# Four-value sums made by adding DMAs, and the last pairs of norm work placed later, in an attention and two-MLP kernel on one Trainium2 core

## The chip, the cores and the metric

The kernel runs on one core of one Trainium2 chip. The time is device microseconds from launch to end. A profiled execution also has a span, from its first to its last instruction. The engines are TensorE (PE, with weight loads as PEld), VectorE (DVE), ScalarE (ACT), GpSimd (POOL) and SyncE (SP), which here only issues DMAs.

## The reference

Inputs are q, k, v of shape (4, 8, 576, 64): batch, head, token, channel. Attention is the sum of a local part and a coarse part, and its output goes through two MLPs.

```python
q_d, k_d, v_d = (t.reshape(B, H, S // 4, 4, D).mean(axis=3) for t in (q, k, v))
out_up = repeat(softmax(scale * q_d @ k_d.T) @ v_d, 4, axis=2)
scores = where(abs(i - j) < 4, scale * q @ k.T, -1e9)
out_local = softmax(scores) @ v
x = (out_up + out_local) as 2304 tokens x 512
# first MLP, d_ff 1536
xn = x / sqrt(mean(x * x) + 1e-6) * rms_g
g = xn @ w_gate;  y = (g * sigmoid(g) * (xn @ w_val)) @ w_out
# second MLP, d_ff 2048
out = maximum(y @ w_in, 0) ** 2 @ w_out2
```

## The kernel before

**Attention** is cut into four groups b of two batches and four heads. A group has 13 units: units 0 to 8 (local) are blocks of 64 queries against a window of 70 keys, units 9 to 12 (down) are the coarse attention of one pair of heads in one batch. The global unit number is g = 13 b + i, 52 in all. Every engine has its own queue, written out as a loop over g, with a lag: at step g PE does `qk(g)` (scores into one of three banks), `transposes(g-3)` and `values(g-4)`; DVE does `maxima(g)`, `subtract(g)` (local units), `sums(g-1)` with a reciprocal; POOL does `normalise(g-1)`, which PE's `transposes` wait for; ACT does `keep_output(g-5)`, `take_turned(g-3)`, `exponent(g)`. Nothing reorders these queues, so what stands first in a queue and waits holds all behind it.

**Other work is hung into these steps** by tables of unit numbers. `sum_four(b, n)` (DVE, L913) makes the sums of four of k and q that the down units need: n = 0, 2 are kd of the two head pairs, n = 1, 3 are qd. `load_vquad(b)` (SP, L396) brings v of a group once more as `vquad`, four consecutive tokens side by side, with four DMAs of 288 KB; `sum_values(b, n)` (DVE, L923) adds them into `vd` in three instructions at units 10, 11, 12. `vd` and `vquad` are single buffers, so SP waits for the sums of group b before it issues `load_vquad(b+1)`, and on SP's queue behind that stand the weights of the first MLP units (`load_w`) and the k, q and v of the group after next.

**POOL also** adds the coarse output to the local one (`add_down`, L521, four per group, at i = 5 to 8 of the next group), and for the first two MLP units prepares weights (`combine` at g = 18 to 21 and 28, 29, 30, 35; `weights_low`, L550).

**The MLPs** run over chunks of 768 tokens. A product of two 128-wide halves is done in seven partial products p = 0 to 6, each in three passes of high and low parts (`product`, L1365), so each chunk needs seven operand pairs `xs[p]`: the high part is cast by ACT (`x_high`, L686), the low part subtracted by DVE (`x_low`, L1013). p = 1, 3, 4, 5 are made from `xcomb`, four differences of quarters of x. For chunk 0 these, the sums of squares, the root, the diagonals (`tmp`, L966), their spreading by PE (`spread`, L1246) and ACT, and the norm (`normalise`, L993, four per chunk) lie in the last units of attention; POOL makes its `xcomb` (L562), and DVE that of later chunks (L1009). PE starts `product(0, 0)` and `product(0, 1)` behind `values(49)`, and the rest of unit 0 behind `values(51)`.

Of the kernel before, what the change touches and what calls it, by code (L numbers as in the profile page):

```python
# [11 lines left out]
KT = DM // 128  # L12
# [18 lines left out]
NG = 4  # L31
# [71 lines left out]
def fused_kernel(nc, q_d, k_d, v_d, w1_d, w2_d, rms_d, out_d):  # L103
# [9 lines left out]
    with ctx:  # L113
# [116 lines left out]
        vq_in = sem("vq_in")  # L230
# [18 lines left out]
        vd_done = sem("vd_done")  # L249
# [8 lines left out]
        xn_done, xcp_done, xc_done = sem("xn_done"), sem("xcp_done"), sem("xc_done")  # L258
# [102 lines left out]

        def score_bank(g):
            return SA[(g + 2) % 3]
# [8 lines left out]
        def _(sp):  # L372
# [18 lines left out]
            def load_vquad(b):  # L391
                ready(sp, vd_done, 3 * b)
                for x in range(2):
                    for kt in range(2):
                        v = v_d[batch0(b) + x][S // 2 * kt:S // 2 * kt + S // 2, D * head0(b):D * head0(b) + GC]
                        sp.dma_start(vquad[:, kt, x, :, :],  # L396
                                     v.rearrange("(p r) n -> p r n", r=FACTOR)).then_inc(vq_in, 16)
# [45 lines left out]
            load_vquad(0)  # L443
            for b in range(1, NG):
# [11 lines left out]
                load_vquad(b)  # L456
# [29 lines left out]
        def _(pool):  # L486
# [36 lines left out]

            def combine(w, n):
# [28 lines left out]
            def combine_x(n):  # L553


                if n == 0:
                    pool.wait_ge(xn_done, KT)
                if n in (1, 3):
                    pool.wait_ge(xcp_done, n)
                x, y = ((part(0, 0, 1), part(0, 0, 0)), (part(0, 1, 1), xcomb[:, 0]),  # L560
                        (part(0, 1, 1), part(0, 0, 1)), (part(0, 1, 0), xcomb[:, 1]))[n]
                nc.gpsimd.tensor_tensor(xcomb[:, n], x, y, ALU.subtract).then_inc(xcp_done, 1)  # L562

            for g in range(G_ALL):
# [12 lines left out]
                if g in COMBINE_X_AT:  # L577
                    combine_x(COMBINE_X_AT.index(g))
# [10 lines left out]
        def _(act):  # L589
# [84 lines left out]
            def x_high(q, p):  # L674
                if q == 0:
# [4 lines left out]
                    ready(act, xcp_done, {1: 2, 3: 3, 4: 1, 5: 4}.get(p, 0))  # L680
                else:
                    if q < N1:
                        act.wait_ge(xn_done, KT * (q + 1))
                    act.wait_ge(xc_done, 4 * (q - 1) + {1: 2, 3: 3, 4: 1, 5: 4}.get(p, 0))
                    act.wait_ge(pr_done, NP * (first_unit(q) - 1) + p + 1)
                nc.scalar.copy(xs[:, p, 0], x_source(q, p)).then_inc(xh_done, 1)  # L686
# [165 lines left out]
        def _(dve):  # L852
# [62 lines left out]
            def sum_values(b, n):  # L915

                if n == 0:
                    dve.wait_ge(vq_in, 64 * (b + 1))
                    ready(dve, pv_done, NU * b)
                else:  # L920
                    dve.wait_ge(vd_done, 3 * b + n)
                first = vd[:, :, :, :] if n else vquad[:, :, :, 0, :]
                nc.vector.tensor_tensor(vd[:, :, :, :], first, vquad[:, :, :, n + 1, :],  # L923
                                        ALU.add).then_inc(vd_done, 1)

# [70 lines left out]
            def combine_x(q, n):  # L996


                if n == 0:
                    dve.wait_ge(xl_done, NP * q)  # L1000
# [4 lines left out]
                if n in (1, 3):  # L1005
                    dve.wait_ge(xc_done, 4 * (q - 1) + n)
# [16 lines left out]
            for g in range(G_ALL):  # L1023
# [9 lines left out]
                if i in SUM_V_AT:  # L1033
                    sum_values(b, SUM_V_AT.index(i))
# [468 lines left out]
```

## Time and profile before

| | us |
|---|---|
| median of 3 runs | 978.68 |
| lowest, highest | 975.21, 984.75 |
| the profiled execution, its time | 975.69 |
| its span | 973.9 |
| PE busy in the span | 939.7 (96%) |
| DVE, POOL, ACT busy | 657.6, 592.6, 432.9 |
| mean granted clock of TensorE | 0.965 |

The profiled execution's time is 1.8 us above its span. In clock columns 1.00 is 2.4 GHz and 0.50 is 1.2 GHz. A wait row names the engine that stood still and what released it.

### The profile page before, as it was taken

How to read it: one execution, taken by the hardware profiler on the slowest of the kernel's cores; microseconds unless marked ns; L12 is line 12 of the kernel's file. 1: busy time of each engine (PE TensorE's matmuls, PEld its weight loads, DVE VectorE, ACT ScalarE, POOL GpSimd, SP SyncE). 2: the span in 40 equal slices, each digit the busy share in tenths (PEclk: the TensorE clock that was granted, in tenths of full speed). 3: DMA queues.
4: the chain of work that ended last, by engine and by line, in shares of the span. 5: the costliest groups of instructions: out<-in, count | busy, mean ns of one | idle time of the engine just before them, and what ended most of it. 6: DMA issues, size and time to landing. Idle time of an engine off the chain costs nothing.

```text
span 973.9 us, 17619 instructions
## 1 busy us (share of the span) xinstructions
PE 939.7 (96%) x6056; PEld 846.1 (87%) x6056; DVE 657.6 (68%) x978; ACT 432.9 (44%) x1029; POOL 592.6 (61%) x627
## 2 busy tenths in 40 slices
PE   6999988999999999999999999999999999999998
PEld 5677766899998999999999998999898989899896
DVE  6689795668888578877555687667774456744453
ACT  3567455544445644445444455333442324332221
POOL 2386576887788768878676775455644445543520
PEclk9689776999999999999999999999999999999999
DMA  9878200322211111121111122121103011030101
GB/s 236 158 179 221 56 1 18 109 66 65 66 44 44 44 44 45 44 66 42 47 44 45 44 87 71 60 77 54 44 22 108 23 43 39 28 109 22 44 1 65
DMA packets 57556, 63.93 MB, mean 66 GB/s; under 512 B 5500, under 2 KB 50428, under 8 KB 57084
## 3 DMA queue, kind: packets, MB, share of 16 engines
q1 hardware_dynamic: 55884, 61.63, 22.3%
q10 hardware_dynamic: 1584, 1.18, 0.4%
q8 instruction: 49, 0.80, 0.3%
q14 instruction: 39, 0.32, 0.1%
HBM read 58.07 MB, written 4.72 MB: 64 GB/s over the span
## 4 chain that ended last, share of the span: by engine, by line
PE 83%; DVE 7%; issue 4%; POOL 3%; ACT 2%; DMA 1%; SPq 1%; ACTq 0%; DVEq 0%; POOLq 0%
PE bank L1365 43%; PE bank L1420 20%; PE bank L1395 14%; DVE xs L1013 1%; PE bank L1283 1%; PE bank L1323 1%; PE bank L1298 1%; PE bank L1277 1%; POOL prob L511 1%; PE bank L1302 1%; ACT xs L686 1%; DMA stage<-w_dram 1%; DMA kp<-k_dram 1%; POOL xcomb L562 1%; DVE mxl L870 1%
## 5 line engine op out<-in xcount | busy, mean ns | idle before, releaser
L1365 PE MATMUL bank<-xs,wst 128*128 128x384 f32 x2520 | 503.1, 339 | 5.1 <-DVE vt L1082 2.8
L1365 PEld LDWEIGHTS bank<-xs,wst 128*128 128x128 f32 x2520 | 441.5, 188 | 29.3 <-issue 10.2
L550 POOL TENSOR_TENSOR wst<-wraw,wst 128x256 fp32r<-128x256 f32 x240 | 230.6, 979 | 141.0 <-ACT wst L651 139.5
L1420 PE MATMUL bank<-wo,gs 128*128 128x512 f32 x864 | 218.4, 393 | 1.4 <-ACT xT L760 0.8
L1395 PE MATMUL bank<-hb,wo 128*128 128x512 f32 x864 | 189.0, 336 | 1.3 <-DVE hb L1092 1.3
L1420 PEld LDWEIGHTS bank<-wo,gs 128*128 128x128 f32 x864 | 160.4, 188 | 29.8 <-DVE gs L1113 1.1
L1395 PEld LDWEIGHTS bank<-hb,wo 128*128 128x128 f32 x864 | 146.0, 188 | 9.9 <-issue 1.6
L1082 DVE TENSOR_TENSOR vt<-u,bank 128x384 f32<-128x384 f32 x120 | 66.2, 552 | 122.6 <-PE bank L1365 122.6
L651 ACT CAST wst<-wraw 128x256 fp32r<-128x256 f32 x360 | 122.9, 407 | 0.0
L533 POOL TENSOR_TENSOR wraw<-wraw,stage 128x256 f32<-128x256 f32 x60 | 51.0, 849 | 93.2 <-DMA wraw<-w_dram 93.1
L736 ACT ACTIVATE sig<-gt 128x384 f32<-128x384 f32 x72 | 37.9, 526 | 125.7 <-DVE gt L1082 124.5
L769 ACT CAST gs<-sig 128x768 fp32r<-128x768 f32 x24 | 20.1, 839 | 149.5 <-DVE sig L1106 149.5
L1082 DVE TENSOR_TENSOR u<-m,bank 128x384 f32<-128x384 f32 x60 | 33.1, 551 | 75.1 <-PE bank L1365 68.1
L544 POOL TENSOR_TENSOR wraw<-wraw 128x256 f32<-128x256 f32 x60 | 56.8, 947 | 35.1 <-PE bank L1365 35.1
L1020 DVE TENSOR_TENSOR wst<-wraw,wst 128x256 fp32r<-128x256 f32 x120 | 70.3, 586 | 1.6 <-ACT wst L651 1.6
L694 ACT COPY m<-bank 128x384 f32<-128x384 f32 x60 | 28.7, 478 | 93.4 <-PE bank L1365 93.4
L550 POOL TENSOR_TENSOR wst<-stage,wst 128x256 fp32r<-128x256 f32 x60 | 65.4, 1091 | 0.0
L1082 DVE TENSOR_TENSOR vt<-vt,bank 128x384 f32<-128x384 f32 x60 | 33.1, 552 | 45.7 <-PE bank L1365 45.5
L539 POOL TENSOR_TENSOR wraw<-wraw 128x256 f32<-128x256 f32 x60 | 60.5, 1009 | 0.0
L727 ACT COPY gt<-bank 128x384 f32<-128x384 f32 x60 | 28.9, 482 | 64.8 <-DVE prod L1088 58.6
L537 POOL TENSOR_TENSOR wraw<-wraw 128x256 f32<-128x256 f32 x60 | 49.9, 831 | 4.5
L511 POOL TENSOR_TENSOR prob<-prob,sml 128x280 f32<-128x280 f32 x36 | 27.7, 770 | 41.0 <-DVE sml L893 40.8
(102 smaller groups left out, 1065.7 us busy)
## 6 DMA issues: line engine op xcount, KB each, us to landing
wraw<-w_dram SPq DMA_DIRECT2D x180, 128.0 KB, 2.3
stage<-w_dram SPq DMA_DIRECT2D x60, 128.0 KB, 2.1
woraw<-w_dram SPq DMA_DIRECT2D x28, 256.0 KB, 3.5
vquad<-v_dram SPq DMA_DIRECT2D x16, 288.0 KB
out_dram<-xT SPq DMA_DIRECT2D x18, 256.0 KB, 2.9
kp<-k_dram SPq DMA_DIRECT2D x3, 1152.0 KB, 8.7
qs<-q_dram SPq DMA_DIRECT2D x3, 1152.0 KB, 14.4
vwin<-v_dram SPq DMA_DIRECT2D x6, 512.0 KB
```

Source lines behind the costliest of these rows:

```text
L533: nc.gpsimd.tensor_tensor(block[4], block[3], stage[:, :], ALU.add).then_inc(wc_done, 1)
L537: nc.gpsimd.tensor_tensor(block[1], block[4], block[0], ALU.subtract).then_inc(wc_done, 1)
L539: nc.gpsimd.tensor_tensor(block[3], block[0], block[3], ALU.subtract).then_inc(wc_done, 1)
L544: nc.gpsimd.tensor_tensor(block[6], block[2], block[1], ALU.subtract).then_inc(wc_done, 1)
L550: nc.gpsimd.tensor_tensor(b[:, 1, :], w_source(w, p), b[:, 0, :].bitcast(fp32), ALU.subtract).then_inc(wlp_done, 1)
L651: nc.scalar.copy(wst[:, s, p, 0, :], w_source(w, p)).then_inc(wh_done, 1)
L736: nc.scalar.activation(sig[:, h], gt[:, h], ACT.Silu).then_inc(sig_done, 1)
L1020: nc.vector.tensor_tensor(b[:, 1, :], w_source(w, p), b[:, 0, :].bitcast(fp32), ALU.subtract).then_inc(wld_done, 1)
L1082: nc.vector.tensor_tensor(out, y, x, ALU.add).then_inc(add_done, 1)
L1365: last = mm(XY[s % 2][:, 0:HC], wst[:, u % 2, p, pw, 128 * k:128 * k + 128], xs[:, p, px, k, :], start=(p not in CONTINUES and i == 0 and ...
L1395: last = mm(out, wo[:, j, pw, 128 * m:128 * m + 128], hb[u % HRING][:, px, t0:t1], start=(j == 0 and i == 0 and (half == 0 or m % 2 == 0)) ...
L1420: last = mm(ACC[t][:, :], gs[:, v % 2, m, px, 128 * t:128 * t + 128], wo[:, 2 * j + m, pw, :], start=(j == 0 and n < 18 and i == 0), stop= ...
```

## The change

The group's sums of four values are no longer made by DVE. SP loads the first of each four values into `vd` (now two buffers, one for even and one for odd groups), and POOL issues, three times per group, a pair of DMAs that read the second, third and fourth value from DRAM and add them onto `vd`. Each pair waits for the pair before it (`vd_in[b][r-1]`, 32), since it adds onto what that wrote. `vquad`, `sum_values` and SP's wait for them are gone; SP's first values wait for the values of the group before the last instead.

The sums of q and k: a down unit now waits for the two sums of its own head pair alone, and the last two sums of a group are made at later units. The spreading, the norm, the `xcomb` differences of chunk 0 (now on DVE, with the same function as for later chunks), `x_high` and `x_low` are moved one to three units later.

```diff
-SPREAD_AT = (43, 44)
-NORM_AT = (45, 45, 46, 46)
-COMBINE_X_AT = (46, 47, 48, 49)
-X_HIGH_AT = (46, 48, 48, 49, 49, 50, 51)
-X_LOW_AT = (47, 49, 49, 50, 50, 51, 52)
+SPREAD_AT = (45, 46)
+NORM_AT = (47, 47, 48, 48)
+COMBINE_X_AT = (49, 49, 50, 50)
+X_HIGH_AT = (49, 50, 50, 51, 51, 51, 51)
+X_LOW_AT = (50, 51, 51, 52, 52, 52, 52)
-SUM_FOUR_AT = (1, 3, 5, 7)
-FIRST_SUM_FOUR_AT = (4, 5, 6, 7)
-SUM_V_AT = (10, 11, 12)
+SUM_FOUR_AT = (1, 3, 6, 9)
+FIRST_SUM_FOUR_AT = (4, 6, 8, 9)
+ADD_V_AT = (1, 4, 9)
+FIRST_ADD_V_AT = (6, 8, 10)
...
-        vquad = sb("vquad", [HK, 2, 2, FACTOR, GC], stack=att)
-        vd = sb("vd", [HK, 2, 2, GC], stack=att)
+        vd = sb("vd", [HK, 2, 2, 2, GC], stack=att)
...
+        def values_of(b, x, r):
+            v = v_d[batch0(b) + x][:, D * head0(b):D * head0(b) + GC]
+            return v.rearrange("(k p r) n -> p r k n", k=2, r=FACTOR)[:, r]
...
-            def load_vquad(b):
-                ready(sp, vd_done, 3 * b)
+            def load_first_values(b):
+                ready(sp, pv_done, NU * (b - 1))
                 for x in range(2):
-                    for kt in range(2):
...
+                    sp.dma_start(vd[:, b % 2, :, x, :], values_of(b, x, 0)).then_inc(vd_in[b][0], 16)
...
+            def add_values(b, r):
+                for x in range(2):
+                    if x == 0:
+                        pool.wait_ge(vd_in[b][r - 1], 32)
+                    nc.gpsimd.dma_start(vd[:, b % 2, :, x, :], values_of(b, x, r),
+                                        accum_op=ALU.add).then_inc(vd_in[b][r], 16)
...
+                add_at = FIRST_ADD_V_AT if b == 0 else ADD_V_AT
+                if i in add_at:
+                    add_values(b, add_at.index(i) + 1)
...
-                if g in COMBINE_X_AT:
-                    combine_x(COMBINE_X_AT.index(g))
...
+                for n in range(4):
+                    if COMBINE_X_AT[n] == g:
+                        combine_x(0, n)
...
-                if i == NL:
-                    pe.wait_ge(ks_done, 4 * (b + 1))
+                if i >= NL:
+                    pe.wait_ge(ks_done, 4 * b + 2 * (down(g)[0] + 1))
...
-                        pe.wait_ge(vd_done, 3 * (b + 1))
+                        pe.wait_ge(vd_in[b][FACTOR - 1], 32)
```

Three places show the order. On DVE, the end of attention before, from the reciprocal of unit 49 (the first row) on, with the low parts `xs`, the value sums `vd` and the maxima `mxd` of unit 50 or 51:

```order
L893 RECIPROCAL smd<-smd 128x3
L923 TENSOR_TENSOR vd<-vd,vquad 72x1024
L1013 TENSOR_TENSOR xs<-xcomb,xs 128x768 x2
L870 TENSOR_REDUCE mxd<-bank 128x3
L891 TENSOR_REDUCE smd<-pd 128x3
L893 RECIPROCAL smd<-smd 128x3
L923 TENSOR_TENSOR vd<-vd,vquad 72x1024
L1013 TENSOR_TENSOR xs<-xcomb,xs 128x768
L891 TENSOR_REDUCE smd<-pd 128x3
L893 RECIPROCAL smd<-smd 128x3
L1013 TENSOR_TENSOR xs<-xT,xs 128x768
```

The same stretch after, again from the reciprocal of unit 49 on:

```order
L897 RECIPROCAL smd<-smd 128x3
L1002 TENSOR_TENSOR xcomb<-xT 128x768
L1002 TENSOR_TENSOR xcomb<-xT,xcomb 128x768
L1006 TENSOR_TENSOR xs<-xT,xs 128x768
L874 TENSOR_REDUCE mxd<-bank 128x3
L895 TENSOR_REDUCE smd<-pd 128x3
L897 RECIPROCAL smd<-smd 128x3
L1006 TENSOR_TENSOR xs<-xcomb,xs 128x768
L1006 TENSOR_TENSOR xs<-xT,xs 128x768
L895 TENSOR_REDUCE smd<-pd 128x3
L897 RECIPROCAL smd<-smd 128x3
L1006 TENSOR_TENSOR xs<-xcomb,xs 128x768 x3
```

The value sums are gone, the differences are new, and four of seven low parts now stand behind the last sums instead of one.

On ACT, before, in the last steps of attention (`pd` is the exponent of a down unit, `xs` a high part, `pdT` the turned weights that PE's `values` wait for):

```order
L610 ACTIVATE pd<-bank,nmd 128x144 x3
L686 CAST xs<-xcomb 128x768
L638 COPY xT<-bank 128x2x2x64
L627 COPY pdT<-bank 72x288 x2
L604 ACTIVATE nmd<-mxd 128x3
L610 ACTIVATE pd<-bank,nmd 128x144 x3
L686 CAST xs<-xT 128x768
L638 COPY xT<-bank 128x2x2x64
L627 COPY pdT<-bank 72x288 x2
```

And after, where the last exponent is followed by four casts:

```order
L612 ACTIVATE pd<-bank,nmd 128x144 x3
L690 CAST xs<-xcomb 128x768
L690 CAST xs<-xT 128x768
L640 COPY xT<-bank 128x2x2x64
L629 COPY pdT<-bank 72x288 x2
L606 ACTIVATE nmd<-mxd 128x3
L612 ACTIVATE pd<-bank,nmd 128x144 x3
L690 CAST xs<-xcomb 128x768 x3
L690 CAST xs<-xT 128x768
L640 COPY xT<-bank 128x2x2x64
L629 COPY pdT<-bank 72x288 x2
```

The last turned weights have moved behind three more casts.

On POOL in group 1, after, units 17 to 19; before, the same rows stood there without the first:

```order
L533 DMA vd<-v_dram 72x2x256 x2
L515 TENSOR_TENSOR prob<-prob,sml 128x4x70
L525 TENSOR_TENSOR xT<-xT,outd 128x576
L545 TENSOR_TENSOR wraw<-wraw,stage 128x256
L515 TENSOR_TENSOR prob<-prob,sml 128x4x70
L525 TENSOR_TENSOR xT<-xT,outd 128x576
L549 TENSOR_TENSOR wraw<-wraw 128x256
```

The pair of DMAs stands ahead of the stretch in which POOL has an addition and a weight step in every unit.

## Rows read from the trace of the kernel before

**Rows 1.** Windows: busy us of each engine (instructions), granted clock, DMA share, GB/s.

```profile
core 0: us, PE busy (x) PEld busy (x) DVE busy (x) ACT busy (x) POOL busy (x), PEclk, DMA share, GB/s
...
27.00:44.00 17.00, 17.00 (x154) 12.71 (x152) 10.04 (x21) 8.78 (x29) 6.69 (x5) 0.52 0.77 129
...
67.00:75.00 8.00, 8.00 (x80) 6.18 (x80) 5.21 (x10) 5.06 (x17) 7.62 (x7) 0.57 0.03 6
...
136.00:163.00 27.00, 21.82 (x156) 15.89 (x155) 21.31 (x30) 16.16 (x42) 21.30 (x11) 0.50 0.00 1
163.00:974.00 811.00, 799.47 (x4270) 737.11 (x4268) 527.74 (x716) 344.42 (x785) 497.88 (x526) 1.00 0.17 53
```

**Rows 2.** Waits, 0 to 175 us: us in total, times, longest.

```profile
PE bank L1283 <- DVE qd L913: 3.7, 3, 1.9
...
POOL wraw L533 <- DMA wraw<-w_dram: 2.6, 1, 2.6
...
PE bank L1298 <- POOL prob L511: 2.4, 2, 1.3
```

**Rows 3.** Timeline of DVE, 24 to 58 us: start, us, instruction.

```profile
25.01 1.32 DVE L913 TENSOR_REDUCE qd<-qs 128x288 f32<-128x1152 f32 x1
```

**Rows 4.** Timeline of PE: score products of down units, two at 0.50, two at 1.00.

```profile
30.07 1.71 PE L1283 MATMUL bank<-kd,qd 64*64 64x144 f32 x12
...
33.76 1.71 PE L1283 MATMUL bank<-kd,qd 64*64 64x144 f32 x12
...
62.56 0.95 PE L1283 MATMUL bank<-kd,qd 64*64 64x144 f32 x12
...
64.70 0.95 PE L1283 MATMUL bank<-kd,qd 64*64 64x144 f32 x12
```

**Rows 5.** Timeline of POOL, groups 1 and 2: the idle time before is in brackets.

```profile
55.24 0.65 POOL L511 TENSOR_TENSOR prob<-prob,sml 128x280 f32<-128x280 f32 x1 [0.75 <-DVE sml L893]
...
65.29 1.63 POOL L511 TENSOR_TENSOR prob<-prob,sml 128x280 f32<-128x280 f32 x1
...
89.89 0.65 POOL L511 TENSOR_TENSOR prob<-prob,sml 128x280 f32<-128x280 f32 x1 [0.58 <-DVE sml L893]
```

**Rows 6.** DMA issues up to 130 us: count, KB, median us to landing.

```profile
wraw<-w_dram SPq DMA_DIRECT2D x6, 128.0 KB, 5.9
```

**Rows 7.** The source line of SP's value loads: issue time in ns min/median/max.

```profile
L396 SPq DMA_DIRECT2D vquad<-v_dram x16: 790/808/925, 10.7 to 112.0; - x16
```

**Rows 8.** The tile xcomb: duration in ns min/median/max, first and last start.

```profile
L1009 DVE TENSOR_TENSOR xcomb<-xT x10: 945/1326/1493, 275.7 to 806.8; 128x768 f32<-128x768 f32 x10
L1009 DVE TENSOR_TENSOR xcomb<-xT,xcomb x10: 946/959/1491, 276.7 to 817.2; 128x768 f32<-128x768 f32 x10
```

**Rows 9.** Timeline of the end of attention, 125 to 182 us.

```profile
142.75 1.51 DVE L923 TENSOR_TENSOR vd<-vquad 72x1024 f32<-72x1024 f32 x1
...
144.19 1.40 DVE L1013 TENSOR_TENSOR xs<-xcomb,xs 128x768 fp32r<-128x768 f32 x1
144.74 2.52 POOL L562 TENSOR_TENSOR xcomb<-xT 128x768 f32<-128x768 f32 x1
...
145.51 2.56 DVE L1013 TENSOR_TENSOR xs<-xT,xs 128x768 fp32r<-128x768 f32 x1
...
149.23 2.46 DVE L923 TENSOR_TENSOR vd<-vd,vquad 72x1024 f32<-72x1024 f32 x1
...
151.62 1.81 DVE L1013 TENSOR_TENSOR xs<-xcomb,xs 128x768 fp32r<-128x768 f32 x2
...
154.25 1.50 PE L1302 MATMUL bank<-ident,pd 128*72 128x128 f32 x6 [2.62 <-POOL pd L511]
...
154.50 0.18 DVE L893 RECIPROCAL smd<-smd 128x3 f32<-128x3 f32 x1
...
155.08 0.84 ACT L686 CAST xs<-xT 128x768 fp32r<-128x768 f32 x1
...
160.06 3.58 PE L1365 MATMUL bank<-xs,wst 128*128 128x384 f32 x12
```

More of the change, by code:

```diff
@@ L248, in fused_kernel @@
         ks_done = sem("ks_done")
-        vd_done = sem("vd_done")
+        vd_in = [[sem(f"vd_in{b}_{r}") for r in range(FACTOR)] for b in range(NG)]
         x_done = sem("x_done")
@@ L442, in _ @@
             load_v(0, V_PARTS[1], V_PARTS[2], v_in[0])
-            load_vquad(0)
+            load_first_values(0)
             for b in range(1, NG):
@@ L455, in _ @@
                 load_v(b, 0, NL, v_in[b])
-                load_vquad(b)
+                load_first_values(b)
                 if b == 1:
@@ L551, in weights_low @@
                                         ALU.subtract).then_inc(wlp_done, 1)
[L553 to L562, printed above, removed]
             for g in range(G_ALL):
@@ L679, in x_high @@
                     act.wait_ge(ks_done, 4 * (NG - 1) if p < 6 else 4 * NG)
-                    ready(act, xcp_done, {1: 2, 3: 3, 4: 1, 5: 4}.get(p, 0))
                 else:
@@ L683, in x_high @@
                         act.wait_ge(xn_done, KT * (q + 1))
-                    act.wait_ge(xc_done, 4 * (q - 1) + {1: 2, 3: 3, 4: 1, 5: 4}.get(p, 0))
                     act.wait_ge(pr_done, NP * (first_unit(q) - 1) + p + 1)
+                if p in (1, 3, 4, 5):
+                    act.wait_ge(xc_done, 4 * q + {1: 2, 3: 3, 4: 1, 5: 4}[p])
+                elif q >= N1:
+                    act.wait_ge(y_done, 6 * (q - N1 + 1))
                 nc.scalar.copy(xs[:, p, 0], x_source(q, p)).then_inc(xh_done, 1)
@@ L913, in sum_four @@
                 nc.vector.reduce_sum(dst, src.rearrange("p a (s r) -> p a s r", r=FACTOR), AX).then_inc(ks_done, 1)
[L915 to L924, printed above, removed]
             def sum_squares(q, k):
@@ L999, in combine_x @@
                 if n == 0:
-                    dve.wait_ge(xl_done, NP * q)
+                    ready(dve, xl_done, NP * q)
                     if q < N1:
@@ L1005, in combine_x @@
                 if n in (1, 3):
-                    dve.wait_ge(xc_done, 4 * (q - 1) + n)
+                    dve.wait_ge(xc_done, 4 * q + n)
                 x, y = ((part(q, 0, 1), part(q, 0, 0)), (part(q, 1, 1), xcomb[:, 0]),
@@ L1258, in qk @@
                     pe.wait_ge(zeroed, 3 * b + 3)
-                if i == NL:
-                    pe.wait_ge(ks_done, 4 * (b + 1))
-                    if b == 0:
+                if i >= NL:
+                    pe.wait_ge(ks_done, 4 * b + 2 * (down(g)[0] + 1))
+                    if b == 0 and i == NL:
                         pe.wait_ge(zeroed, 7)
@@ L1333, in values @@
                             c = D * (2 * p + h)
-                            last = mm(output_bank(g)[halves[h], 0:SD], vd[:, kt, x, c:c + D],
+                            last = mm(output_bank(g)[halves[h], 0:SD], vd[:, b % 2, kt, x, c:c + D],
                                       pdT[:, n % 2, kt, :, h, :], start=(kt == 0), stop=(kt == 1))
```

8 lines of the change are left out of this document (1 added, 7 removed).

## The prediction

> **What bounds the kernel now.** I read the windows first, since they say which part can move at all. From 163 us on PE is busy 799.5 of 811 us at clock 1.00, while DVE and POOL have slack [rows 1]: the MLPs run at PE's pace, and the change leaves their instructions alone. So all that can be won or lost lies in the first 163 us and in where the first product starts, 160.06 us [rows 9]. There no engine is the bound for long. In local units DVE and PE are nearly level; at two places PE waits for a DVE sum of four, 3.7 us in three times, the longest 1.9 [rows 2]; POOL holds PE at two transposes, 2.4 us, and once waits 2.6 us for weights [rows 2]. And the clock: behind such gaps it is granted at about half, 17 us from 27 us and 27 us from 136 us [rows 1]. A down unit then takes 3.69 us of PE, and 2.14 at full clock [rows 4] (the distance of two starts). So a gap costs more than itself, but only where PE and not DVE is the bound in the slow stretch.
>
> **Group 0.** Before, PE's unit 9 waits for all four sums of k and q, the last made by the 1.32 us instruction at 25.01 [rows 3]; PE waits 1.9 us for it [rows 2]. After, unit 9 needs two sums, made by unit 6, and the third stands in unit 8, the fourth in unit 9, where the trace has DVE idle before its maxima and the value sum is gone. The wait goes (1.9 us), and one reduction of 1.32 us leaves DVE's queue ahead of PE's next scores. The two overlap; what is then late is the normalised weights of unit 6, which wait for DVE as before. Between 1.9 and 3.2 us I take **-2.6**. Whether the slow clock behind the gap goes too is a rival below; I think not, since PE is still held to DVE's pace there.
>
> The **DVE value sums** of groups 0 to 2 lie in down units in which PE is the bound (17.0 of 17 us busy from 27 us, DVE 10.0 [rows 1]). Taking them out wins nothing there: cover is PE's own work.
>
> **What POOL pays.** 24 DMAs are new on POOL, in pairs. No row shows POOL issuing one. The nearest is SP's issue of the same values with 72 partitions, 0.81 us [rows 7]; below it, nothing; above, the 2.5 us that a POOL instruction of 768 columns took beside DVE [rows 9]. I take 0.8, 1.6 us for a pair. Queued behind a pair is the next `normalise`, which PE's transposes need. In group 1 the pair of unit 17 has 0.75 us of POOL idle time to fall into, and after it POOL is in one piece until its weights at 65.29 are late for PE [rows 5]: 1.6 - 0.75 = 0.85 us. The pair of unit 22 stands right behind that: 1.6 us, of which I let 0.45 be hidden in the slow clock that follows. **+2.0** for group 1. In group 2 the weights arrive earlier, since SP no longer waits for sums before it loads them: POOL's wait of 2.6 us goes, of which PE felt 1.1 of the 2.4 us [rows 2]. Against this stands the pair of unit 30 with 0.58 us of idle time behind it [rows 5] and more in the next units; the pair of unit 35 lies in the slow stretch. **-0.5**.
>
> **Does a pair wait?** The second pair of a group needs the first landed, three units later (3 x 2.14 = 6.4 us; in group 0 two units). Loads of 128 KB took 5.9 us to land in this stretch [rows 6]; a pair moves 288 KB, but its DMAs run side by side. I take 5.9: no wait in groups 1 to 3, up to 2 us in group 0, inside units that PE takes 3.69 us for. The price of a longer landing is the second rival.
>
> The Trainium skill, DMA: Bandwidth & Descriptors, section Anatomy of one DMA, has about 2.0 us fixed plus bytes over 436 GB/s for a DMA that GpSimd issues. Estimated from that page, 144 KB lands in 2.3 us and no pair ever waits; the trace disagrees while other loads run, 5.9 us [rows 6].
>
> **The end of attention.** DVE is busy 21.3 of the last 27 us, and nearly all of it up to 158 us [rows 1, 9]. Ahead of the reciprocal at 154.50 this goes: value sums 1.51 + 2.46, and the low parts of p = 1 to 4, 1.40 + 2.56 + 1.81, now behind it; together 9.74 us. This comes: four differences, 1.33 + 0.96 + 1.33 + 0.96 = 4.58 us [rows 8]. The reciprocal comes 5.2 us earlier. But it is not what is late then. ACT now has four casts behind its last exponent instead of one, ahead of the turned weights of unit 49, for which `transposes(50)` needs a free bank and `values(49)` the data; `product(0, 0)` stands behind both. Before, that cast ends at 155.92 and the product starts 4.14 us later [rows 9]. After, the exponent ends some 5.2 us earlier, at about 149.9, four casts of 0.83 end at 153.2, and 4.14 later the product starts at 157.3: **-2.8**. The four low parts behind the last sums cost 4 x 0.95 us and are ready before `product(0, 3)`: covered by the products ahead of them, 3.58 us for two. POOL's differences, two of them here and up to 2.52 us each, go from beside the last normalised weights, for which PE waits 2.62 us [rows 9]; that wait is in the same 5.2 us and not counted twice. PE no longer meets the diagonals right when DVE makes them, since the spreading is two units later; but the next scores are then bound by the same DVE queue, so I count nothing.
>
> **Sum.** -2.6 + 2.0 - 0.5 - 2.8 = -3.9 us. Against the profiled execution, 975.7 - 3.9 = 971.8. The median shown is 3.0 us above that execution, the lowest run 0.5 below it; I take **972**.
>
> **Rivals.**
> *The slow clock of group 0 goes away.* For it: the gap that stands right ahead of it is the one that the change removes. Against it: PE stays at DVE's pace and POOL may wait for DMAs. Four down units at 2.14 instead of 3.69 us [rows 4] give 6.2 us more: 965.6, say 966. The next group's k and q would have to be there at 34 us; SP had them issued well before.
>
> *The additions land late (slower).* An adding DMA also reads what it changes. If it takes twice the 5.9 us, 11.8 us, POOL stands at the second pair of groups 1, 2 and 3 for 11.8 - 6.4 = 5.4 us each, and `normalise` with it, and in group 0 twice for about 7, of which two slow units' slack takes half. PE has about one unit (2.1 us) in hand each time. 3 x (5.4 - 2.1) + 7 = 17 us, less 3.9 won: about 13 us more, 988. The point at which it decides is a landing of about 8.4 us, from which the waits exceed PE's reserve. For it: landings of 5.9 us under load already [rows 6]. Against it: the engines' queues are quiet after the bulk loads of a group.
>
> *Issuing is dear on POOL.* When POOL and DVE ran 768 columns at once, both took about 2.5 us [rows 9] where DVE's later ones take 0.95 at best [rows 8]. If each new DMA takes 2.0 us instead of 0.8, the pairs at units 17, 22, 30 and 35 cost 2.4 us more each, about three of them felt: +7, 979. The Trainium skill, SBUF — State Buffer, section Who interferes with whom, says that a GpSimd DMA's descriptors are written by GpSimd and starve while DVE holds the shared ports. It speaks against this change; no row here has such a DMA.
>
> **Chances.** Sum as worked out 0.42 (its own range 967 to 977); the fast clock 0.25 (960 to 969); late additions 0.15; dear issue 0.12; others 0.06. A run of this kernel can tell about 1%, 9.8 us, from no change: 968.9 and 988.5 are the bounds. Faster by over 1%: 0.25 of the clock case, 0.08 from the low end of the sum, 0.04 others: 0.37. Slower by over 1%: most of the late additions with landings beyond 12 us, 0.13, some of the rest: 0.17. Within: 0.46. The range takes in the fast clock without its tail and the late additions up to 12 us: 959 to 987.
>
> **What the profile after would show.** Right: no `PE L1283 <- DVE qd` wait near 24 us; POOL issue rows of about 0.8 us; POOL idle before the second pairs under 1 us; the first product at about 153 to 157 us, with ACT's casts ahead of it; twelve value sums less on DVE and four differences more; MLPs unchanged in length. Wrong: PEclk at full in the slice from 27 us (then 966); POOL waiting for `vd` DMAs by several us with PE behind it (then 985 and more); the clock low for longer than the stretches of [rows 1], from gaps that I took for hidden.

## The result, and the profile after

The changed kernel takes **1000.81 us** (median of 4 runs, 999.85 to 1004.85), the kernel before on the same chip 978.84 us (975.21 to 984.75): a ratio of 1.0217, 95% interval 1.018 to 1.0255. I had said 972, with a range of 959 to 987. It is slower, and outside the range.

First the stages. The columns of the windows are those of [rows 1].

```profile
core 0: us, PE busy (x) PEld busy (x) DVE busy (x) ACT busy (x) POOL busy (x), PEclk, DMA share, GB/s
27.00:44.00 17.00, 8.03 (x82) 5.72 (x78) 5.56 (x12) 5.43 (x18) 3.85 (x4) 0.70 1.13 243
67.00:75.00 8.00, 8.00 (x88) 5.93 (x86) 4.10 (x9) 3.06 (x8) 1.97 (x4) 0.52 0.22 52
136.00:163.00 27.00, 25.59 (x364) 19.40 (x363) 24.62 (x53) 12.92 (x35) 17.00 (x20) 0.87 0.18 29
185.00:998.00 813.00, 802.12 (x4280) 739.71 (x4278) 524.59 (x717) 344.84 (x786) 493.64 (x526) 1.00 0.17 53
```

The last line is the MLPs: as before PE is busy for all but 11 us of them at clock 1.00. From the first product to the end of the span it is 998.4 - 185.0 = 813.4 us, before 973.9 - 160.06 = 813.8 [rows 1, 9]. So the whole loss lies in attention, and the first line shows where: from 27 to 44 us PE worked all 17 us before [rows 1] and now works 8.0, while no other engine is busier than before and the DMA share is up from 0.77 to 1.13. The starts of some units' scores on PE, read from its timeline of both kernels, give it group by group:

| start of | before, us | after, us | later by |
|---|---|---|---|
| scores of unit 11 (third down unit of group 0) | 33.8 | 29.1 | -4.7 |
| scores of unit 13 (first of group 1) | 41.6 | 45.3 | 3.7 |
| scores of unit 14 | 44.5 | 59.8 | 15.3 |
| scores of unit 17 | 50.7 | 71.1 | 20.4 |
| scores of unit 26 (first of group 2) | 73.0 | 93.5 | 20.5 |
| scores of unit 39 (first of group 3) | 108.8 | 135.5 | 26.7 |
| scores of unit 51 (the last) | 147.1 | 170.8 | 23.7 |
| first product | 160.1 | 185.0 | 24.9 |

Group 0 starts well (4.7 us won by its third down unit); from there to unit 17, four units into group 1, 25 us are lost; group 1 after unit 17 loses nothing; group 2 loses 6.2; group 3 wins 3.0 and the stretch behind it gives 1.3 of that back. Who waited for whom, up to 175 us (us in total, times, longest):

```profile
POOL vd L533 <- DMA vd<-v_dram: 22.8, 3, 9.9
...
PE bank L1292 <- POOL prob L515: 13.8, 5, 6.6
...
PE bank L1296 <- POOL pd L515: 7.2, 2, 5.5
...
PE bank L1328 <- DMA vd<-v_dram: 5.0, 1, 5.0
...
PE bank L1277 <- DVE qd L917: 3.2, 2, 3.1
```

L533 is the adding DMA, L515 `normalise`, L1292 and L1296 the transposes, L1328 the value product, L1277 the score product of down units. POOL waits three times, 22.8 us, for an addition to land; its next instruction, `normalise`, stands behind that wait, and PE's transposes behind `normalise`. In [rows 2] POOL held PE at the transposes of local units for 2.4 us, and in the same view at those of down units for 2.9; now it is 13.8 and 7.2. The last row is the fourth sum of q and k of group 3, now made later: PE waits 3.1 us for it at 167 us, and waited 1.5 there before. The three waits in POOL's timeline (in brackets the idle time ahead of the row):

```profile
22.05 2.42 POOL L533 DMA_DIRECT2D vd<-v_dram  x2
...
36.07 2.30 POOL L533 DMA_DIRECT2D vd<-v_dram  x2 [9.88 <-DMA vd<-v_dram]
...
48.88 2.30 POOL L533 DMA_DIRECT2D vd<-v_dram  x2 [8.96 <-DMA vd<-v_dram]
...
111.34 2.29 POOL L533 DMA_DIRECT2D vd<-v_dram  x2 [3.94 <-DMA vd<-v_dram]
```

And PE behind them, with half the clock from about 33 us on, so that its transposes and products also take 1.07 us instead of 0.63:

```profile
39.12 1.07 PE L1292 MATMUL bank<-ident,prob 128*70 128x128 f32 x4 [6.59 <-POOL prob L515]
...
52.18 1.50 PE L1296 MATMUL bank<-ident,pd 128*72 128x128 f32 x6 [5.53 <-POOL pd L515]
...
58.67 1.23 PE L1328 MATMUL bank<-pdT,vd 72*64 72x144 f32 x8 [4.99 <-DMA vd<-v_dram]
```

The chain that ended last (start, us, what) runs through the same landings: the three of group 0 one behind the other, and the first of group 2.

```profile
22.92 12.78 DMA vd<-v_dram
36.80 11.64 DMA vd<-v_dram
49.62 8.91 DMA vd<-v_dram
...
100.13 10.77 DMA vd<-v_dram
```

Landings of 8.9 to 12.8 us are not what an addition takes when nothing else moves: the pair of group 3 issued at 153.5 us gave, in the view of its source line (min/median/max of the two DMAs),

```profile
DMA to landing us min/median/max: 3.7/4.1/4.6
```

The change itself brought part of these loads beside the additions. SP no longer waits for the value sums of group 0, so it issues the k and q of group 2 (1152 KB each) some 15 us earlier than before, right ahead of group 0's second pair. SP's timeline, before and after:

```profile
47.68 0.38 SPq L403 DMA_DIRECT2D kp<-k_dram  x1
```

```profile
33.07 0.38 SPq L407 DMA_DIRECT2D kp<-k_dram  x1
```

So the first theory was: the additions land late where SP's bulk loads for the next group are under way (the DMA share is 1.13 between 27 and 44 us), and the wait for the landing stands on POOL, ahead of the softmax. The rivals: the moved sums, norms and combinations cost the time; issuing 24 DMAs on POOL does; an addition in a chain lands late by itself.

### The profile page after: what moved, and what is told of

Same layout as the page of the kernel before. It is cut to its first block, busy times and chain, and to the rows that moved or that the text cites. A ratio compares the mean times of both kernels' runs of the same rounds, so it can differ in the third digit from the quotient of the medians.

```text
span 998.4 us, 17632 instructions
## 1 busy us (share of the span) xinstructions
PE 940.4 (94%) x6056; PEld 846.2 (85%) x6056; DVE 647.5 (65%) x970; ACT 433.5 (43%) x1029; POOL 591.7 (59%) x647
## 4 chain that ended last, share of the span: by engine, by line
PE 81%; DVE 5%; DMA 5%; issue 3%; POOL 2%; ACT 2%; SPq 0%; ACTq 0%; DVEq 0%
PE bank L1359 42%; PE bank L1414 20%; PE bank L1389 14%; DMA vd<-v_dram 4%; PE bank L1271 1%; PE bank L1296 1%; DVE xs L1006 1%; PE bank L1328 1%; POOL vd L533 1%; PE bank L1292 1%; ACT xs L690 1%; PE bank L1317 1%; DMA kp<-k_dram 1%; POOL prob L515 1%; PE bank L1266 1%
## 5 line engine op out<-in xcount | busy, mean ns | idle before, releaser
L562 POOL TENSOR_TENSOR wst<-wraw,wst 128x256 fp32r<-128x256 f32 x240 | 226.3, 961 | 145.1 <-ACT wst L653 143.8
L1076 DVE TENSOR_TENSOR u<-m,bank 128x384 f32<-128x384 f32 x60 | 33.1, 552 | 73.8 <-PE bank L1359 69.5
L556 POOL TENSOR_TENSOR wraw<-wraw 128x256 f32<-128x256 f32 x60 | 57.7, 961 | 37.5 <-PE bank L1359 37.5
L1013 DVE TENSOR_TENSOR wst<-wraw,wst 128x256 fp32r<-128x256 f32 x120 | 72.7, 606 | 1.5 <-ACT wst L653 1.5
L562 POOL TENSOR_TENSOR wst<-stage,wst 128x256 fp32r<-128x256 f32 x60 | 68.7, 1145 | 0.0
L1076 DVE TENSOR_TENSOR vt<-vt,bank 128x384 f32<-128x384 f32 x60 | 33.1, 552 | 45.9 <-PE bank L1359 45.6
L551 POOL TENSOR_TENSOR wraw<-wraw 128x256 f32<-128x256 f32 x60 | 59.8, 996 | 0.0
L515 POOL TENSOR_TENSOR prob<-prob,sml 128x280 f32<-128x280 f32 x36 | 31.0, 862 | 43.4 <-DVE sml L897 43.3
## 6 DMA issues: line engine op xcount, KB each, us to landing
kp<-k_dram SPq DMA_DIRECT2D x3, 1152.0 KB, 11.5
```

What stands on the lines that cost most here:

```text
L515: nc.gpsimd.tensor_tensor(w, w, sums_of(g)[:, :, None].broadcast_to(shape_of(g)), ALU.mult).then_inc(nrm_done, 1)
L551: nc.gpsimd.tensor_tensor(block[3], block[0], block[3], ALU.subtract).then_inc(wc_done, 1)
L556: nc.gpsimd.tensor_tensor(block[6], block[2], block[1], ALU.subtract).then_inc(wc_done, 1)
L562: nc.gpsimd.tensor_tensor(b[:, 1, :], w_source(w, p), b[:, 0, :].bitcast(fp32), ALU.subtract).then_inc(wlp_done, 1)
L1013: nc.vector.tensor_tensor(b[:, 1, :], w_source(w, p), b[:, 0, :].bitcast(fp32), ALU.subtract).then_inc(wld_done, 1)
L1076: nc.vector.tensor_tensor(out, y, x, ALU.add).then_inc(add_done, 1)
```

## Experiments

L numbers move by a few lines from kernel to kernel, and the edits are shown in part. Ratios are to the kernel before on the same chip, with their 95% interval; "last stretch" is the time from the scores of the last unit to the first product, 13.0 us before and 14.2 after.

### Which part costs: the moves or the additions

**e1_moves** keeps every table of the change but makes the value sums as before: `vquad`, `load_vquad` and `sum_values` are back.

```diff
+SUM_V_AT = (10, 11, 12)
-ADD_V_AT = (1, 4, 9)
-FIRST_ADD_V_AT = (6, 8, 10)
-                add_at = FIRST_ADD_V_AT if b == 0 else ADD_V_AT
-                if i in add_at:
-                    add_values(b, add_at.index(i) + 1)
```

> All of the change but the additions: pairs wait for their own sums, norms and combinations sit at the later units, and the sums of the values stay with three vector additions per group. Theory (the additions land late and hold POOL): the 24 us are not in here; 975 to 981 us, the first product at 157 to 161 us after the start. Rival (the moved sums, norms and combinations cost the time): 990 us or more, first product after 170 us. If my prediction's term for the end of attention holds, this lands near 976.

Measured: 975.65 us, 0.9975 (0.9949 to 1.0001). The total is in the theory's range. In the profiled run, the longest of its ten, the first product starts at 163.4: later than the theory's 157 to 161 and short of the rival's 170. The 24 us are not in the moves.

**e2_adds** is the opposite: additions at the changed kernel's units, the other tables of before.

```diff
-SUM_FOUR_AT = (1, 3, 6, 9)
-FIRST_SUM_FOUR_AT = (4, 6, 8, 9)
+SUM_FOUR_AT = (1, 3, 5, 7)
+FIRST_SUM_FOUR_AT = (4, 5, 6, 7)
```

(and SPREAD_AT to X_LOW_AT, with POOL's `combine_x`, as before)

> Only the additions, at the changed kernel's units; sums of keys and queries, norms and combinations stay where the kernel before has them. Theory (late landings hold POOL): 997 to 1005 us, with POOL waiting some 9 to 10 us before the second and the third pair of group 0 and some 4 us once in group 2. Rival (the moves cost the time): 976 to 985 us.

Measured: 1006.5 us, 1.0301 (1.0256 to 1.0346). The time is 1.5 us above the theory's range. POOL waits 8.8 and 8.3 us in group 0 and 4.6 in group 2, about as said. The additions alone cost more than the whole change. The rival with the moves has fallen.

### Where do late landings come from

**e5_quiet** holds SP back before group 1's loads until group 0's last addition has landed.

```diff
             for b in range(1, NG):
+                if b == 1:
+                    sp.wait_ge(vd_in[0][FACTOR - 1], 32)
```

> The changed kernel, but SP holds group 1's bulk loads back until group 0's last addition has landed. Theory (the landings are late because bulk loads hold the DMA engines): each addition of group 0 lands in 4 to 6 us in place of 12, no wait of POOL for it above 3 us; group 1 then waits for its own loads, total 985 to 1000 us. Rival (chained additions from this queue land late by themselves): landings stay at 10 us or more in group 0 and the total goes above 1005 us, since the loads come later still.

Measured: 1005.24 us, 1.0275 (1.0231 to 1.0318). By the time alone the rival would have it: it is 5.2 us above the theory's range and 0.2 above the rival's 1005. The landings decide between them, and are what the kernel was for. The chain that ended last:

```profile
22.16 5.33 DMA vd<-v_dram
28.60 4.74 DMA vd<-v_dram
34.52 4.38 DMA vd<-v_dram
45.72 10.86 DMA vd<-v_dram
57.74 13.33 DMA vd<-v_dram
```

The first three are group 0's additions, 12.8, 11.6 and 8.9 us with the loads beside them and 5.3, 4.7 and 4.4 without. The fourth is group 1's first row of values, at the end of the delayed loads, and the fifth group 1's first addition, which now meets group 2's loads. The late landing has moved with the bulk loads; the time has not come back, since group 1's k and q now come late: q lands at 48.1 us and the first scores start at 48.2, PE having stood for 11.4 us. The Trainium skill, DMA: Bandwidth & Descriptors, section Issuing engines are not separate DMA queues, says that DMAs of all issuing engines run on the same DMA engines and interleave; these five rows agree.

**e12_from1** keeps vector additions in group 0 and has adding DMAs in groups 1 to 3 (with the later norms and combinations, without the later key and query sums). The edit is shown against e8_norms below, which has those alone.

```diff
+ADD_V_AT = (1, 4, 9)
+FIRST_ADDED = 1
...
-                if i in SUM_V_AT:
+                if i in SUM_V_AT and b < FIRST_ADDED:
...
+                if b >= FIRST_ADDED and i in ADD_V_AT:
+                    add_values(b, ADD_V_AT.index(i) + 1)
```

> As the kernel with additions in group 3 alone, but with additions in groups 1, 2 and 3; group 0 keeps the vector additions. It splits the loss of the changed kernel by group. Theory (group 0 holds some 20 of the 25 us, the late landing of group 2 some 4): 976 to 983 us. Rival (POOL's issuing costs in every group, 2 to 3 us each): 985 us or more.

Measured: 991.02 us, 1.0141 (1.0106 to 1.0176). That is in the rival's range, and my theory that the loss belongs to group 0 was wrong. But the rival's reason, POOL's issuing in every group, does not hold either: group 3 has three pairs too, and from its first scores to those of its last unit takes 32.7 us, in e8_norms without any pair 32.5. With group 0 quick again, SP issued group 2's loads at 45 to 55 us, right into group 1's first addition, which had landed in 5.0 us in the changed kernel and now took 12.7. POOL's timeline, and PE behind it:

```profile
61.77 2.30 POOL L542 DMA_DIRECT2D vquad<-v_dram  x2 [7.61 <-DMA vquad<-v_dram]
```

```profile
64.82 1.07 PE L1313 MATMUL bank<-ident,prob 128*70 128x128 f32 x4 [7.94 <-POOL prob L525]
```

Between the first scores of group 1 and those of group 2 lie 43.8 us in place of 31.4; group 2 loses 5.7 us, with one landing of 10.9 us, as in the changed kernel. What costs is not a group but an addition that meets a bulk load while POOL's queue waits for it.

**e10_last** is the same with FIRST_ADDED = 3: additions in group 3 alone, where no bulk load runs.

> Norms, combinations and casts of the first chunk at the later units (0.993 of before by itself), and additions in group 3 alone, where the changed kernel's landed in 4 us; groups 0 to 2 keep the vector additions, and the key and query sums stay where the kernel before has them. Theory (no landing is late where no bulk load runs, and DVE, busy 17.8 of the last 18.0 us before the first product, is freed of three additions of 1.2 us): no wait of POOL for a landing, the last stretch 14 to 15 us in place of 18.0, total 968 to 974 us. Rival (POOL's 6.9 us for three pairs come back in group 3): 975 to 981 us.

Measured: 975.5 us, 0.9975 (0.9952 to 0.9998). No POOL wait for a landing; all six DMAs landed in 3.6 to 4.6 us. Last stretch 15.7 us. The total is 1.5 us above the theory's range and in the rival's. The rival's reason does not show in the trace: group 3 is as short as in e8_norms (32.7 us against 32.5), and the last stretch 2.3 us shorter. So the theory's mechanism is confirmed by the landings and the stretches, and its gain in the total is not.

### Why POOL still stood when it had nothing to wait for

**e3_own** gives the second and third pair buffers of their own.

```diff
+        vx = sb("vx", [HK, 2, 2, 2, GC], stack=att)
...
+                dst = vd[:, b % 2] if r == 1 else vx[:, r - 2]
+                if r == 1:
+                    pool.wait_ge(vd_in[b][0], 32)
+                else:
+                    pool.wait_ge(vx_zero, r - 1) if b == 0 else pool.wait_ge(vd_in[b - 1][r], 32)
                 for x in range(2):
-                    if x == 0:
-                        pool.wait_ge(vd_in[b][r - 1], 32)
-                    nc.gpsimd.dma_start(vd[:, b % 2, :, x, :], values_of(b, x, r),
+                    nc.gpsimd.dma_start(dst[:, :, x, :], values_of(b, x, r),
```

> The changed kernel, but the second and the third pair of each group add into buffers of their own, so that no pair waits for the one before; the products read the first buffer only, so the values of these two rows are left out of the result. POOL issues the same 24 DMAs. Theory (the wait on POOL for the landing is the cost): the two waits of 9.9 and 9.0 us go, PE may still wait a few us for the last landing of group 0; 980 to 990 us. Rival (issuing 24 DMAs on POOL is dear, whatever they wait for): 995 us or more. Rival (the landing is late in itself and PE waits for it instead of POOL): PE's first value product of group 0 waits over 8 us, 990 to 995 us.

Measured: 1000.48 us, 1.0235 (1.0183 to 1.0287). A miss, and the most instructive one. By the time alone the rival of dear issuing would have it (995 or more), but the issue rows are as long as before, 1.12 to 1.59 us but for one pair. POOL stands nearly as long as in the changed kernel (9.9 and 7.5 us instead of 9.9 and 9.0), and the profile names no semaphore for it:

```profile
37.60 2.30 POOL L538 DMA_DIRECT2D vx<-v_dram  x2 [9.88 <-issue]
...
48.97 2.30 POOL L538 DMA_DIRECT2D vx<-v_dram  x2 [7.52 <-issue]
```

The first pair, issued at 23.2 and 24.1, landed 11.5 and 13.2 us later, at 34.7 and 37.3. So POOL could not issue the next pair while the last was out, wait or no wait. Three kernels look for what is limited. Like this one they leave values out of the sums and serve for the timing alone.

**e4_plain** copies instead of adding, all three pairs into buffers of their own (`vx` with three slots, no `accum_op`; the additions are left out).

> As the kernel with a buffer for each pair, but the six DMAs of a group copy and add nothing, and POOL waits for none of the same group; the products read the first row of four only. The question is why POOL still stood for 9.9 and 7.5 us before the second and the third pair of group 0 where nothing had to be waited for. Theory A (POOL's queue takes no third DMA while two are out, whatever they do): the gaps stay, 8 to 12 us each in group 0, the time stays within 995 to 1004 us. Theory B (an adding DMA has to land before the next is issued): with copies the gaps fall under 1 us and the time falls to 980 to 990 us, PE waiting for the landing at most.

Measured: 978.5 us, 0.9966 (0.9933 to 1.0). POOL's issues in group 0:

```profile
21.55 1.55 POOL L534 DMA_DIRECT2D vx<-v_dram  x2
...
25.62 1.41 POOL L534 DMA_DIRECT2D vx<-v_dram  x2
...
33.74 1.42 POOL L534 DMA_DIRECT2D vx<-v_dram  x2 [3.01 <-issue]
```

The second pair went at once, with two copies out; the third stood 3.0 us, until the first pair had landed (its copies at 31.7 and 33.4). Both theories are half wrong: four copies may be out, not two, and copies do stop the queue. The time is below both ranges and agrees with the rest: the same bytes, landing 8.4 to 11.0 us after the issue, but POOL stands 3 us in group 0 and not 19.

**e6_half** has one adding DMA a pair instead of two:

```diff
-                for x in range(2):
+                for x in range(1):
```

> As the kernel with a buffer for each pair, but with one adding DMA in place of two, so 12 in all (the rows of each group's second batch are left out of the sums). Theory A (two DMAs may be out, a third waits): the one before the second place goes at once, and the gap before the third is what is left of the first landing, under 5 us; 983 to 992 us. Theory B (an addition must have landed before POOL issues again): the gap before the second stays over 7 us although only one is out; 990 to 1000 us.

Measured: 977.81 us, 0.9968 (0.994 to 0.9995), below the range of theory A.

```profile
23.47 1.26 POOL L538 DMA_DIRECT2D vd<-v_dram  x1
...
27.92 1.12 POOL L538 DMA_DIRECT2D vx<-v_dram  x1
...
35.83 1.14 POOL L538 DMA_DIRECT2D vx<-v_dram  x1 [2.80 <-issue]
```

The second goes with one out, the third waits for the first landing (23.5 + 12.1 = 35.6). Two additions may be out, so theory B has fallen. Its landings took 9.9 to 12.4 us in group 0, about as long as in the changed kernel, and yet cost little: POOL stands for 2.8 us.

**e9_rows** has two DMAs a pair with 72 rows each instead of 144:

```diff
-                    nc.gpsimd.dma_start(dst[:, :, x, :], values_of(b, x, r),
+                    nc.gpsimd.dma_start(dst[:, 0, x, :], values_of(b, x, r)[:, 0],
```

> As the kernel with a buffer for each pair and two adding DMAs a pair (24 in all), but each DMA has 72 of its 144 rows, so each pair has as many rows as the single DMA of the kernel with one DMA a pair (half the rows are left out of the sums). Theory A1 (POOL's queue limits the rows that are out): the second pair of group 0 goes at once, the third waits 2 to 5 us; time 974 to 984 us. Theory A2 (it limits the number of adding DMAs that are out, to two): the second pair waits about as long as with full rows, 6 to 10 us, and the time is 990 to 1000 us.

Measured: 973.94 us, 0.9971 (0.9935 to 1.0006), at the lower end of theory A1.

```profile
27.45 1.70 POOL L538 DMA_DIRECT2D vx<-v_dram  x2
...
32.50 0.84 POOL L538 DMA_DIRECT2D vx<-v_dram  x1
...
35.00 0.85 POOL L538 DMA_DIRECT2D vx<-v_dram  x1 [1.66 <-issue]
```

The second pair goes while two additions are out, and the fifth DMA at 32.5 while four are out (the first landed at 33.1): theory A2 has fallen, and what is limited grows with the size of the DMAs. Before POOL first stood, 360 rows of additions (here) or 576 rows of copies (e4_plain) had been issued with nothing landed; 432 rows of additions (e3_own, e6_half) or 720 of copies were not taken. If rows are what counts, a row of an addition takes the room of more than 1.3 and less than 2 rows of a copy. Whether it is rows or bytes (a row is 1 KB in all of them) is not told apart, and a plain count of what is out does not explain when POOL goes on: in e3_own only 144 rows were out from 34.7 us, and it stood until 37.3, while e6_half issued with 144 out. How the limit is counted stays open. With half the rows the landings of group 0 were still 7.0 to 11.0 us, so it is not the additions' own bytes that take the time.

### Could other units save it

It was still open whether the price in group 0 is POOL standing ahead of normalisations or the length of the chain. Two kernels give opposite signs.

**e13_late**

```diff
-FIRST_ADD_V_AT = (6, 8, 10)
+FIRST_ADD_V_AT = (6, 10, 12)
```

> The changed kernel with group 0's second and third pair two units later (units 10 and 12 in place of 8 and 10), so that POOL normalises more before it stands. Theory (in group 0 the length of the chain sets the time: the first row, then three additions of 9 to 13 us, one behind the other, against a first value product that wants them at about 32 us): the third addition lands at 55 to 59 us as before, and the total stays, 996 to 1003 us. Rival (what costs is that POOL stands ahead of a normalisation): 984 to 993 us.

**e14_ahead**

```diff
-FIRST_ADD_V_AT = (6, 8, 10)
+FIRST_ADD_V_AT = (2, 6, 9)
...
+            load_first_values(0)
             load_v(0, 0, V_PARTS[0], v_part[0])
...
-            load_first_values(0)
```

> The changed kernel with the first row of group 0 at the head of SP's queue and group 0's pairs at units 2, 6 and 9, so that the chain begins some 8 us earlier. Theory (chain length): the third addition lands at 46 to 51 us in place of 57.8, total 988 to 995 us. Rival (POOL standing costs, and it now stands earlier and as long): no gain, 999 to 1006 us.

Measured: e13_late 1006.83 us, 1.0277 (1.0236 to 1.0318); e14_ahead 997.42 us, 1.0195 (1.0132 to 1.0257). Their chains, e13_late first:

```profile
21.86 13.22 DMA vd<-v_dram
36.18 17.75 DMA vd<-v_dram
55.12 7.46 DMA vd<-v_dram
```

```profile
17.85 15.59 DMA vd<-v_dram
34.53 10.71 DMA vd<-v_dram
46.42 8.39 DMA vd<-v_dram
```

e13_late misses both ranges: its time is 3.8 us above the theory's. Later units save nothing: PE, no longer held by POOL so early, waits 21.2 us in one piece at its first value product of down units, and the third landing comes at 62.6 us instead of 58.5, since the second met the loads for longer (17.8 us). The rival, which asked for a gain, has fallen. The earlier chain of e14_ahead ends at 54.8 us; I had said 46 to 51, but the first landing grew from 12.8 to 15.6 us. Its total lies between the two ranges. It is 3.4 us below the changed kernel's (0.2% by the two ratios); the chain ends 3.7 us earlier, but the two intervals overlap, so the gain itself is not shown.

### The two moved parts by themselves

**e7_sums** has the key and query sums at the later units and the finer wait, and nothing else of the change.

```diff
-                if i == NL:
-                    pe.wait_ge(ks_done, 4 * (b + 1))
+                if i >= NL:
+                    pe.wait_ge(ks_done, 4 * b + 2 * (down(g)[0] + 1))
```

> The kernel before with one part of the change: the sums of keys and queries at the later units, and each pair of scores waiting for its own sums. All moves together gave 0.9975 of before while the stretch from the last unit's scores to the first product grew from 13.0 to 18.2 us. Theory (that growth comes from norms and combinations at units 45 to 52, and the sums gain what the total gained beside it): 970 to 974 us, the last stretch 12 to 14 us. Rival (the clock spreads such times and neither part does anything): 976 to 981 us.

Measured: 979.9 us, 1.0001 (0.9974 to 1.0028). The last stretch is 13.1 us as the theory had it, the total is in the rival's range, and the sums gain nothing. In its trace group 1 starts 3.9 us earlier than before (37.6 against 41.6), and group 3 later (111.7 against 108.8): what group 0 wins is lost again by then. Before group 1's first scores PE stands for 4.1 us, until the q of group 1 has landed at 37.5 us, 21.5 us after SP issued it: however quick group 0 is, group 1 could not start earlier.

**e8_norms** has the other part: SPREAD_AT to X_LOW_AT and `combine_x` on DVE.

> The kernel before with the other part: norms, combinations and casts of the first chunk at the later units, combinations on DVE. Theory (the casts and subtractions now end later than the last pair): last unit's scores to first product 16 to 19 us, in place of 13.0, total 979 to 984 us. Rival (my prediction's term: DVE is freed earlier and the pair's reciprocal comes some 3 us sooner): last stretch 9 to 12 us, total 974 to 977 us.

Measured: 974.99 us, 0.9934 (0.991 to 0.9958), the best of all kernels against its own reference. The windows of group 3 and of the last stretch, for the kernel before and then for this one:

```profile
108.80:147.00 38.20, 32.57 (x418) 24.67 (x416) 35.59 (x70) 18.48 (x50) 23.44 (x21) 0.77 0.14 36
147.00:160.00 13.00, 9.83 (x66) 6.36 (x63) 11.13 (x15) 8.74 (x23) 11.40 (x6) 0.50 0.00 1
```

```profile
108.40:140.90 32.50, 29.03 (x418) 21.79 (x416) 28.95 (x64) 15.11 (x43) 16.68 (x18) 0.89 0.16 43
140.90:158.90 18.00, 8.76 (x66) 5.97 (x62) 17.79 (x24) 11.91 (x30) 10.42 (x4) 0.56 0.00 0
```

Group 3 loses 6.6 us of DVE work and gets 5.7 us shorter, at a higher clock; the last stretch gets 5.0 longer with DVE busy 17.8 of its 18.0 us. The theory had the last stretch right (16 to 19), the rival the total (974 to 977): I had not thought of group 3 as the place that gains. In these two executions the first product comes only 1.1 us earlier (158.9 against 160.1), and the profiled execution of the kernel before was 3.0 us quicker than its median; where the rest of the 5.5 us between the medians lies, these traces don't show.

**e11_early** asks whether the DVE sums of values in that last stretch can be moved out of it without any DMA.

```diff
+LAST_SUM_V_AT = (2, 4, 6)
...
-                if i in SUM_V_AT:
-                    sum_values(b, SUM_V_AT.index(i))
+                sum_v_at = LAST_SUM_V_AT if b == NG - 1 else SUM_V_AT
+                if i in sum_v_at:
+                    sum_values(b, sum_v_at.index(i))
```

> The same later units for norms, combinations and casts, no adding DMA at all, and the three vector additions of group 3 moved from its units 10 to 12 to its units 2, 4 and 6. Theory (DVE is the bound of the last stretch alone): last stretch 14 to 15 us in place of 18.0, total 968 to 974 us. Rival (DVE is as full in the rest of group 3, so the 3.6 us only change their place): total 974 to 978 us.

Measured: 974.38 us, 0.9963 (0.9945 to 0.9982). Last stretch 15.7 us, group 3 33.7 instead of 32.5: the total is in the rival's range; DVE is busy 32.2 of 33.7 us in group 3 and nearly all of the last stretch. e8_norms, e10_last and e11_early all lie below 1 against their references; which of them is best is not told apart, since e8_norms ran in another comparison. Each of them is quicker than both kernels, than the one before by 0.2 to 0.7%; none of them has an adding DMA where a bulk load runs.

## Why the prediction was wrong

- **MLPs unchanged in length**: right, 813.4 us against 813.8.
- **Does a pair wait?** This is the step that failed. I took 5.9 us for a landing from [rows 6] and concluded "no wait in groups 1 to 3, up to 2 us in group 0". Measured: 12.8, 11.6 and 8.9 us in group 0 and 10.8 in group 2, where bulk loads run, and 3.5 to 5.1 us in the other pairs. In group 0 that makes 9.9 and 9.0 us of POOL standing and 5.0 of PE, in group 2 3.9. The row that I took did not stand for these DMAs: its six loads of weights landed in 5.8 to 6.1 us each, and SP had issued all of them ahead of the bulk k and q of a group. The k and q right behind them, 1152 KB each, took 8.3 and 8.7 us and 13.2 and 14.4 in the same trace, and in the changed kernel the same weights took 8.7 to 9.1 us at 31 to 33 us and 2.3 to 2.6 at 94 to 96. Nor are the DMA engines quiet after a group's loads have been issued, as I argued against the rival: [rows 1] has a DMA share of 0.77 from 27 to 44 us, and the change moved group 2's k and q to 33 us. I had counted the earlier loads only as a gain, for the weights of group 2. e5_quiet shows that the loads make the difference, e10_last and e12_from1 that the time follows them. The rule of the Trainium skill quoted with this step (DMA: Bandwidth & Descriptors, Anatomy of one DMA), 2.3 us for 144 KB, was not reached even in the quiet groups, where 3.5 us is the least, and 2.7 us for the plain copies of e4_plain.
- **The rival "additions land late"** had the right mechanism, at 0.15, and the wrong size: 988. It doubled the 5.9 us, near the 12.8 measured, but laid the waits on groups 1 to 3 at 3.3 us each and halved the two of group 0 for "two slow units' slack". There is no such slack: in group 0 the first row and three additions stand in one line and end at 58.5 us, where PE had its third down unit's scores at 29.1. e13_late shows that two units later do not mend this, and e3_own that a second limit, POOL's queue, stands behind the wait.
- **What POOL pays**: 1.6 us a pair was too low; the rows show 2.3 (24 DMAs of 1.10 to 1.59 us). That this costs +2.0 in group 1 was too high all the same: from unit 17 to group 2 it is 22.5 us now and 22.3 before, and group 3 of e10_last is not made longer by its three pairs. The rival "issuing is dear" named 2.0 us for one; 1.40 is the median, and its cost is not felt.
- **Group 0, -2.6**: the wait on the fourth sum has gone as said, and by its third down unit PE is 4.7 us ahead, more than I took, since the clock stays at 1.00 until about 32 us. The gain is spent at once in POOL's first wait. By itself (e7_sums) it gains 3.9 us at group 1 and nothing at the end; in e1_moves, which has the same sums, group 1 starts at 41.7 us and has gained nothing even there. The rival of the fast clock took k and q of group 1 as there at 34 us since SP had issued them: q had been issued at 15.6 us and took 22.2 us in the kernel before.
- **The slow clock of group 0 goes**: it moved instead, to a longer stretch from about 33 to 74 us, behind the waits for landings.
- **The end of attention, -2.8**: from group 3's start to the first product it is 49.5 us instead of 51.2, so -1.7, but by another way: group 3 wins 3.0 us from the work moved out of it, and the last stretch loses 1.3. The four casts of ACT stand there as I said, and PE waits 4.9 us for the turned weights behind them, all counted. Without the adding DMAs the last stretch is 18 us (e1_moves, e8_norms) and not 14.2: three vector additions are what the DMAs do take off DVE there.
- **The forecast's sum**: of the 24.9 us by which the first product is late, 25.1 are lost between unit 11 and unit 17, where the chain of group 0 ends, and 6.2 in group 2 (the forecast had +2.0 for POOL in group 1 and -0.5 in group 2); against them stand -4.7 in group 0 (forecast -2.6) and -1.7 at the end (forecast -2.8). That the DVE sums of values in groups 0 to 2 cost nothing was not tested apart.

## What to carry to other kernels

A DMA that waits for a DMA takes its engine's whole queue along, so price the wait at the landing under the load that will run beside it, not by a row of DMAs that stood ahead of that load, and add the landings up where they form a chain. Before a compute engine issues DMAs between steps of a pipeline, ask how much may be out on its queue: it can stand there without any wait in the code. And work taken off an engine pays where that engine is the bound (here DVE in group 3 and behind it), which is also where no bulk load ran. A wait taken out of SP's queue lets its bulk loads start earlier; ask what they will then meet.

## What the runs showed of the hardware

- An adding DMA from POOL's queue (72 partitions, 144 rows of 1 KB) has an issue row of 1.10 to 1.59 us on POOL, a plain copy of the same shape 0.69 to 0.85; a pair of additions, whose rows overlap, takes 2.3 us. In six other kernels (e2_adds, e3_own, e5_quiet, e12_from1, e13_late, e14_ahead) the third pair of group 1 took 1.78 to 2.39 us a DMA; why is open.
- It lands in 3.5 to 5.1 us in the changed kernel when no bulk load runs (up to 5.7 in the others), the copy in 2.7 to 3.1. Beside SP's bulk loads the later one of a pair took 7.5 to 17.8, and with half the rows it was still 7.0 to 11.0 in group 0 of e9_rows.
- POOL's queue took at most 360 rows of additions or 576 rows of copies before it stood; 432 and 720 it did not take. The next issue stood for up to 9.9 us, shown as idle time that ends with "issue", with no releaser.
